# Split-precision attention and gated layers: which engine makes the low parts of the probabilities, and in what order the first and the last head pair run

**Profile.** The page is one execution under the profiler, slowest core; times in us unless marked ns, Lnnn a source line. Parts: engine busy times, 40 slices in busy tenths (PEclk is TensorE's granted clock), DMA queues, the critical chain, the costliest instruction groups (busy, mean ns, idle before and its releaser), DMA issues.

```text
span 1291.0 us, 26235 instructions
## 1 busy us (share of the span) xinstructions
PE 1279.6 (99%) x10980; PEld 1152.0 (89%) x10980; DVE 604.9 (47%) x904; ACT 588.9 (46%) x1081; POOL 364.6 (28%) x312
## 2 busy tenths in 40 slices
PE   8999999999999999999999999999999999999999
PEld 6999999999999999888888888888988888888888
DVE  6788788888887878443212111111156222222222
ACT  3777777777777776743322222222245212121111
POOL 4566766666666666510000000000000000000000
PEclk9999999999999999999999999999999999999999
DMA  4222222222222211021000000001052000000001
GB/s 141 66 69 64 71 75 74 75 74 75 75 74 74 75 56 38 20 67 49 17 1 1 1 1 1 1 1 49 2 180 98 1 1 34 1 33 1 33 5 46
DMA packets 26007, 58.60 MB, mean 45 GB/s; under 512 B 7200, under 2 KB 8736, under 8 KB 25888
## 3 DMA queue, kind: packets, MB, share of 16 engines
q1 hardware_dynamic: 25888, 56.91, 13.9%
HBM read 52.04 MB, written 4.79 MB: 44 GB/s over the span
## 4 chain that ended last, share of the span: by engine, by line
PE 97%; DVE 1%; POOL 0%; DMA 0%; issue 0%; ACT 0%; SPq 0%; POOLq 0%; DVEq 0%; ACTq 0%
PE psum L945 19%; PE psum L946 19%; PE psum L947 19%; PE psum L1021 18%; PE psum L962 10%; PE psum L998 9%; PE psum L1000 3%; DVE mx L734 1%; PE psum L973 1%; DMA kraw<-in_kT 0%; POOL pL L464 0%; POOL kL L450 0%; ACT pH L554 0%; PE psum L1031 0%; POOL qsum L492 0%
## 5 line engine op out<-in xcount | busy, mean ns | idle before, releaser
L734 DVE TENSOR_REDUCE mx<-psum 128x2 f32<-128x768 f32 x240 | 228.5, 957 | 72.0 <-PE psum L962 69.8
L554 ACT ACTIVATE pH<-psum 128x576 fp32r<-128x576 f32 x288 | 187.9, 653 | 145.6 <-PE psum L1000 142.7
L464 POOL TENSOR_TENSOR pL<-pF,pH 128x576 fp32r<-128x576 f32 x111 | 158.3, 1426 | 148.2 <-ACT pF L561 148.1
L876 DVE TENSOR_TENSOR gL<-gF,gH 128x512 fp32r<-128x512 f32 (+1 forms) x80 | 52.2, 653 | 310.3 <-ACT gH L636 310.3
L1021 PE MATMUL psum<-pH,vH 64*128 64x288 f32 x1152 | 187.9, 297 | 1.9 <-POOL pL L464 0.9
L1021 PE MATMUL psum<-pH,vL 64*128 64x288 f32 x1152 | 185.6, 292 | 0.0
L1021 PE MATMUL psum<-pL,vH 64*128 64x288 f32 x1152 | 185.4, 292 | 0.0
L633 ACT ACTIVATE gF<-psum 128x512 f32<-128x512 f32 (+1 forms) x80 | 44.4, 556 | 269.8 <-PE psum L947 269.8
L768 DVE TENSOR_TENSOR pL<-psum,pH 128x576 fp32r<-128x576 f32 x177 | 132.8, 750 | 35.1 <-ACT psum L563 35.1
L1021 PEld LDWEIGHTS psum<-pH,vH 64*128 64x128 f32 x1152 | 123.5, 185 | 4.4 <-POOL pL L464 1.6
L1021 PEld LDWEIGHTS psum<-pH,vL 64*128 64x128 f32 x1152 | 123.9, 185 | 0.0
(11 more groups left out here) (104 smaller groups left out, 2799.0 us busy)
## 6 DMA issues: line engine op xcount, KB each, us to landing
vraw<-in_v SPq DMA_DIRECT2D x16, 576.0 KB, 4.6
qraw<-in_qT SPq DMA_DIRECT2D x15, 576.0 KB, 5.0
kraw<-in_kT SPq DMA_DIRECT2D x15, 576.0 KB, 3.8
rsums<-recips SPq DMA_DIRECT2D x32, 144.0 KB, 3.1
wstage<-in_w_in SPq DMA_DIRECT2D x16, 256.0 KB, 4.6
fstage<-in_w3T SPq DMA_DIRECT2D x8, 512.0 KB, 4.7
w12stage<-in_w SPq DMA_DIRECT2D x8, 512.0 KB, 4.7
outT<-oS SPq DMA_DIRECT2D x4, 1024.0 KB, 4.2
```

The lines of the kernel that those rows point to most:

```text
L464: pool.tensor_tensor(pL[r][:], pF[pool_order(n) % 2][:], pH[r][:].bitcast(F32), ALU.subtract).then_inc(pL_pool, 1)
L554: act.activation(pH[r][:], scores, ACT.Exp, scale=SCALE).then_inc(pH_ready, 1)
L734: dve.tensor_reduce(mx[:, qt, :, kb], bank[:, :, 0:KW], AX.X, ALU.max).then_inc(max_taken, 1)
L876: dve.tensor_tensor(gL[r][:, w], gF[:, w], gH[r][:, w].bitcast(F32), ALU.subtract).then_inc(gL_ready, 1)
```

**Starting point.**

| what | value |
|---|---|
| median of 3 runs | 1292.6 us |
| profiled execution, its own time | 1292.74 us |
| its span | 1291.0 us |
| granted TensorE clock | 1.0 throughout |
| TensorE busy | 1279.6 us, 99% |
| VectorE, ScalarE, GpSimd busy | 604.9, 588.9, 364.6 us |
| share of TensorE in the chain of waits | 97% |
| TensorE's listed waits for low parts from GpSimd | 0.9 us in 3 times, all in the last pair |
| first key block's low part on VectorE | from 5.52 us, for 0.55 us |
| transfer of the reciprocals, issue to landing | 3.1 us median |
| pair's unit, with a block of scores for the maxima | about 1.85 us |

**Computes.**

```python
def attn(q, k, v):                  # q, k, v: (4, 8, 1152, 64) float32
    q_pool = q.reshape(B, H, S // 2, 2, D).mean(axis=3)      # 576 queries
    scores = D ** -0.5 * q_pool @ k.T
    attn = exp(scores - scores.max(-1)); attn /= attn.sum(-1) + 1e-9
    return attn @ v
x = attn(q, k, v) as (2304, 512)    # tokens x (heads, head_dim)
h = x @ w_in;  x = (h * sigmoid(h)) @ w_out                  # w_in (512, 2048), w_out (2048, 512)
a = x @ w1; b = x @ w2; out = ((a * b) @ w3) @ w_out2        # w1, w2 (512, 1024), w3 (1024, 1024), w_out2 (1024, 512)
```

**Change tried.** GpSimd makes the low parts of units 1, 2, 5, 7, 10, 11, 15 and 16 of the first 15 pairs, instead of 1, 4, 7, 10, 13, 15 and 16 of all 16. In the last pair VectorE makes all of them, and ScalarE writes the full exponentials to the two SBUF buffers, so that the scores' bank is free once these are written. GpSimd's other work is put in another order, with the first half of `normalize` ahead of the low part of unit 10. At the start the third key block is loaded and split ahead of the second query half, and 16 filler slots stand ahead of the first scores instead of 22. In the first pair the block of unit 2 moves behind `score_t`. Two casts of `v` move by a unit on VectorE, the even halves of the negated maxima are placed with one copy instead of two, and the next pair's `v` is loaded after the reciprocals are spread.

```diff
--- before.py
+++ after.py
@@ -60,7 +60,7 @@
     ITEMS = len(ITEM)
     ITEM_STEP = {17: 0, 0: 1, **{s: s for s in range(2, 10)}, **{s: s - 1 for s in range(11, 16)}}
     BLOCK_AT = {17: 10, 0: 10, 2: 0, **{s: s + 1 for s in range(3, 10)}, 11: 0, **{s: s - 8 for s in range(12, 16)}}
-    POOL_UNITS = (1, 4, 7, 10, 13, 15, 16)
+    POOL_UNITS = (1, 2, 5, 7, 10, 11, 15, 16)
     RING = 4
     assert NC == 9 and Q <= 1024 and KW <= 512 and ITEMS == QT * KB == 15
 
@@ -109,7 +109,7 @@
             kL = [sb(f"kL{j}", [S], F32R, st) for j in range(2)]
             qH = [sb(f"qH{j}", [QPAD], F32R, st) for j in range(2)]
             qL = [sb(f"qL{j}", [QPAD], F32R, st) for j in range(2)]
-            mrow = [sb(f"mrow{j}", [Q], F32R, st) for j in range(2)]
+            mrow = [sb(f"mrow{j}", [QPAD], F32R, st) for j in range(2)]
             vH = sb("vH", [NC, 3, D], F32R, st)
             vL = sb("vL", [NC, 3, D], F32R, st)
             pF = [sb(f"pF{r}", [2, HALF], F32, st) for r in range(2)]
@@ -269,16 +269,23 @@
 
             return slice(0, min(TILE, TOK - t * TILE))
 
-        LO_POOL = len(POOL_UNITS) * PAIRS - 1
+        LO_POOL = len(POOL_UNITS) * (PAIRS - 1)
+        LAST = UNITS * (PAIRS - 1)
         LO_DVE = ALL - LO_POOL
 
         def by_pool(n):
 
-            return n % UNITS in POOL_UNITS and n != ALL - 2
+            return n < LAST and n % UNITS in POOL_UNITS
 
         def pool_order(n):
 
-            return n // UNITS * len(POOL_UNITS) + sum(1 for u in POOL_UNITS if u < n % UNITS) - (n == ALL - 1)
+            if n >= LAST:
+                return LO_POOL
+            return n // UNITS * len(POOL_UNITS) + sum(1 for u in POOL_UNITS if u < n % UNITS)
+
+        IN_SBUF = [n for n in range(ALL) if by_pool(n) or n >= LAST]
+        SLOT = {n: i % 2 for i, n in enumerate(IN_SBUF)}
+        SLOT_BEFORE = {n: IN_SBUF[i - 2] for i, n in enumerate(IN_SBUF) if i >= 2}
 
         def lo_done(n):
 
@@ -366,8 +373,8 @@
             first_q(0)
             first_k(0)
             first_k(1)
+            first_k(2)
             first_q(1)
-            first_k(2)
             sp.dma_start(consts[:], consts_in).then_inc(consts_loaded, 16)
             load_v(0)
             load_q(1)
@@ -381,10 +388,10 @@
                     load_k(p + 2)
                 if p > 0:
                     pack_sums(p - 1)
+                if p > 0:
+                    spread_rsums(p - 1)
                 if p + 1 < PAIRS:
                     load_v(p + 1)
-                if p > 0:
-                    spread_rsums(p - 1)
 
             sp.wait_ge(winL_ready, PAIRS)
             for c in range(C1):
@@ -461,7 +468,7 @@
                 pool.wait_ge(pH_ready, n + 1)
                 need(pool, pv_done, 2 * (n - RING + 1))
                 r = n % RING
-                pool.tensor_tensor(pL[r][:], pF[pool_order(n) % 2][:], pH[r][:].bitcast(F32), ALU.subtract
+                pool.tensor_tensor(pL[r][:], pF[SLOT[n]][:], pH[r][:].bitcast(F32), ALU.subtract
                                    ).then_inc(pL_pool, 1)
 
             def w_lo(i):
@@ -488,10 +495,10 @@
             pool.memset(vH[:, :, 1, :].bitcast(F32), 1.0).then_inc(const_ready, 1)
             pool.wait_ge(kL_ready, 1)
             k_lo(0, 1)
+            k_lo(0, 2)
             pool.wait_ge(q_first[1], 16)
             pool.tensor_tensor(qsum[:, qhalf(1)], qraw[:, 0, qhalf(1)], qraw[:, 1, qhalf(1)], ALU.add
                                ).then_inc(q_summed, 1)
-            k_lo(0, 2)
             pool.wait_ge(qL_ready, 1)
             q_lo(0, 1)
             v_lo(0, 0)
@@ -501,39 +508,44 @@
             v_lo(0, 1)
             k_lo(1, 1)
 
-            for p in range(PAIRS):
-                first, more, more2 = p == 0, p + 1 < PAIRS, p + 2 < PAIRS
+            for p in range(PAIRS - 1):
+                first, more2 = p == 0, p + 2 < PAIRS
                 n = UNITS * p
-                if more:
-                    k_lo(p + 1, 2)
+                k_lo(p + 1, 2)
                 p_lo(n + 1)
+                p_lo(n + 2)
                 if not first:
                     v_lo(p, 1)
-                if more:
-                    q_lo(p + 1, 1)
-                p_lo(n + 4)
+                q_lo(p + 1, 1)
+                p_lo(n + 5)
                 v_lo(p, 2)
                 if more2:
                     sum_q(p + 2)
                 p_lo(n + 7)
                 w_lo(p)
-                p_lo(n + 10)
                 if more2:
                     q_lo(p + 2, 0)
                 if not first:
-                    normalize(p - 1, 1, (qL_ready, 2 * (p + 2) + 1) if more2 else lo_done(n + 10))
+                    normalize(p - 1, 1, (qL_ready, 2 * (p + 2) + 1) if more2 else (winL_ready, p + 1))
+                p_lo(n + 10)
+                p_lo(n + 11)
+                if not first:
                     normalize(p - 1, 0, (normalized, 2 * p - 1))
-                p_lo(n + 13)
                 if more2:
                     k_lo(p + 2, 0)
                 p_lo(n + 15)
-                if by_pool(n + 16):
-                    p_lo(n + 16)
-                if more:
-                    v_lo(p + 1, 0)
+                p_lo(n + 16)
+                v_lo(p + 1, 0)
                 if more2:
                     k_lo(p + 2, 1)
-            normalize(PAIRS - 1, 1, lo_done(ALL - 3))
+
+            p = PAIRS - 1
+            v_lo(p, 1)
+            v_lo(p, 2)
+            w_lo(p)
+            normalize(p - 1, 1, (winL_ready, PAIRS))
+            normalize(p - 1, 0, (normalized, 2 * p - 1))
+            normalize(PAIRS - 1, 1, (normalized, 2 * p))
             normalize(PAIRS - 1, 0, (normalized, 2 * PAIRS - 1))
 
 
@@ -556,9 +568,10 @@
                     place_even(between)
                 if n % NC == 1 and n > NC:
                     take_o((n - NC) // UNITS, (n - NC) // NC % 2)
-                if by_pool(n):
-                    need(act, pL_pool, pool_order(n) - 1)
-                    act.activation(pF[pool_order(n) % 2][:], scores, ACT.Exp, scale=SCALE).then_inc(pF_ready, 1)
+                if n in SLOT:
+                    if n in SLOT_BEFORE:
+                        act.wait_ge(*lo_done(SLOT_BEFORE[n]))
+                    act.activation(pF[SLOT[n]][:], scores, ACT.Exp, scale=SCALE).then_inc(pF_ready, 1)
                 else:
                     act.activation(scores, scores, ACT.Exp, scale=SCALE).then_inc(pF_ready, 1)
 
@@ -566,10 +579,8 @@
 
                 act.wait_ge(m_turned, 2 * (p + 1))
                 need(act, st_scored, 2 * UNITS * (p - 1))
-                last = Q // P * P
-                act.copy(mrow[p % 2][:, 0:last].rearrange("p (t e d) -> p t e d", e=2, d=D)[:, :, 0, :],
-                         pairbank[0][:, 0, 0:last // 2].rearrange("p (t d) -> p t d", d=D)).then_inc(m_placed_even, 1)
-                act.copy(mrow[p % 2][:, last:Q], pairbank[0][:, 0, last // 2:last // 2 + D]).then_inc(m_placed_even, 1)
+                act.copy(mrow[p % 2][:].rearrange("p (t e d) -> p t e d", e=2, d=D)[:, :, 0, :],
+                         pairbank[0][:, 0, 0:QT * D].rearrange("p (t d) -> p t d", d=D)).then_inc(m_placed_even, 1)
 
             def q_hi(p, a):
                 act.wait_ge(*((q_first_summed, 1) if (p, a) == (0, 0) else (q_summed, p + 1)))
@@ -589,8 +600,8 @@
             q_hi(0, 0)
             k_hi(0, 0)
             k_hi(0, 1)
+            k_hi(0, 2)
             q_hi(0, 1)
-            k_hi(0, 2)
             act.wait_ge(consts_loaded, 16)
             act.copy(identR[:], consts[:, 0, :]).then_inc(const_ready, 1)
             act.copy(selR[:], consts[:, 1, :]).then_inc(const_ready, 1)
@@ -765,7 +776,8 @@
                 dve.wait_ge(pF_ready, n + 1)
                 dve.wait_ge(pH_ready, n + 1)
                 need(dve, pv_done, 2 * (n - RING + 1))
-                dve.tensor_tensor(pL[r][:], stbank[n % 2], pH[r][:].bitcast(F32), ALU.subtract).then_inc(pL_dve, 1)
+                exact = pF[SLOT[n]][:] if n in SLOT else stbank[n % 2]
+                dve.tensor_tensor(pL[r][:], exact, pH[r][:].bitcast(F32), ALU.subtract).then_inc(pL_dve, 1)
 
             def w_hi(i):
                 dve.wait_ge(wstage_loaded, 16 * (i + 1))
@@ -819,14 +831,14 @@
                         take_o(p, 0)
                     if u == 16 and more:
                         reduce_max(p + 1)
+                    if u == LAG + 1 and not first:
+                        v_hi(p, 1)
                     if n > 0 and not by_pool(n - 1):
                         p_lo(n - 1)
                     if u == 16 and more:
                         negate_hi(p + 1)
                         negate_lo(p + 1)
-                    if u == 2 and not first:
-                        v_hi(p, 1)
-                    if u == 5:
+                    if u == 6:
                         v_hi(p, 2)
                     if u == 5 and not first:
                         guard_sums(p - 1)
@@ -985,10 +997,10 @@
 
                 n, a, c, j = UNITS * p + u, u // NC, u % NC, p % 2
```

(10 more changed lines are left out.)

**Estimate beforehand.** The prediction took TensorE to bound the kernel, busy for 1279.6 of 1291.0 us. Its terms, 0.9 + 0.5 + 1.3 + 1.4 - 0.5 = 3.6 us less, led from 1292.6 to 1289.0 us, range 1284.8 to 1292.7.

**Effect.** Change in run time: -0.83%.

The changed kernel took 1282.31 us (median; 1281.82 to 1282.74), the kernel before in the same comparison 1292.82 us. The ratio is 0.9917, with a 95% interval from 0.9906 to 0.9928: 10.5 us less, where 3.6 us were forecast. The profiled execution took 1281.82 us, its span is 1279.7 us, and the mean granted clock is 1.00 as before.

The account below looks back on a forecast made before the run.

Parts of the forecast that it names:

- moving low parts: Middle of the attention: moving them from VectorE to GpSimd buys little, as TensorE's matmuls follow with almost no gap.
- one low part less where a reduction came late: Pairs 1 to 14, VectorE: TensorE no longer pauses behind that reduction; 0.1 us a pair, 1.4 us less.
- The charge for the multiplication ahead of unit 10's low part: GpSimd, ahead of unit 10: the multiplication by the reciprocals delays that low part; 0.04 us a pair, 0.5 us more.
- a tie: Unit 10: its low part ends near 213.7 us, just when TensorE wants it, at 213.72.
- the prediction's strongest way to slower: Unit 10's low part 0.5 us late in 14 pairs: 7 us lost, 1295.5 us; slower by over 0.2%: chance 0.11.
- Fewer fillers and the third key block sooner: Start: first scores begin about 0.4 us sooner and the reductions' 0.53 us idle goes; 0.9 us less.
- the moved block: First pair, behind unit 2's scores: four score steps of 0.13 run inside a 1.14 us wait; 0.5 us less.
- The last pair: VectorE makes each low part in 0.76 us where GpSimd took 1.42; scores wait for ScalarE alone; 1.3 us less.

**Why the prediction was wrong: the right side, a third of the size.**

**Main cause.** 8.5 of the 11.3 us that the span lost (10.5 us in the medians) lie in pairs 1 to 14, 0.61 us a pair. There TensorE had paused three times a pair because the reduction of a block of scores started late on VectorE, behind the low part of unit 2, the low part of unit 11 or a value cast, and the next block of scores uses the same PSUM banks. With the sharing of the low parts and the two casts put back into the changed kernel, pairs 1 to 14 took 7.9 us longer and the whole 1290.7 us, against 1282.3; with these two parts and the new order of the loads alone in the kernel before, it took 1285.0 us, against 1292.5.

**The step that failed.** The prediction said that in the middle of the attention the matmuls follow one another with almost no gap, so that moving low parts buys little there, and put 0.1 us a pair on it; it measured 0.61. The mechanism was named (one low part less where a reduction came late), but at one place only, by a guess from one row, and the value casts got no term at all. It took TensorE's listed waits and its 99% for the absence of pauses. Ends of matmuls are modelled, and pauses of 0.1 to 0.2 us vanish in them. The trace of before held the numbers: steps of 2.08, 1.98 and 2.12 us from units 3, 4 and 13 beside 1.85 us for an even one, 0.6 us a pair. The missed terms are these three: the cast of the second value piece moved behind a reduction (0.17 us a pair; put back alone, with the third piece's cast, the kernel took 1285.3 us), unit 2 off VectorE (0.13 us) and unit 11 off it (0.28 us). They hang together: with the old sharing of the low parts, the moved casts made the kernel 1.7 us slower and not faster, since the second piece's cast then stands with unit 2's low part ahead of one reduction (step of 2.11 us) and the third piece's comes later than GpSimd wants it. A last 0.06 us is at the turn of the maxima, where one copy took the place of two.

**The charge for the multiplication ahead of unit 10's low part** was 0.04 us a pair, and the step there did grow by 0.02. That the two are near is luck, as the reason given was not the right one. The prediction let the reciprocals land as late as before, and so saw a tie. In the changed kernel they are spread at 199.90 us in the pair where the kernel before has 207.28, and with unit 10 at 205.83 instead of 210.26 that is 3.0 us sooner. This comes from the queue's new order, a part of the change that the prediction never priced. Without it the prediction's strongest way to slower (this low part late in every pair, 7 us) did happen, at 20 us: the sharing and the casts alone took 1312.8 us, with 23.1 us of waits for that low part. In three of those pairs the granted clock of TensorE also fell to half for 3.4 us soon after such a wait, which lengthened the steps behind it by 4 us in the profiled execution.

**The start and the first pair.** Fewer fillers and the third key block sooner were put at 0.9 us and the moved block at 0.5 us. The profile shows 0.99 us to the first transposed scores. In pair 0 the first five steps took 9.62 instead of 10.06 us, 0.44 us less; the other 0.37 us of that pair's gain lie in its later steps, most of it in the one from unit 13 (2.12 to 1.84 us). Both sizes held in that profile, but the second is not the moved block's alone: with that block moved and the old sharing of the low parts the five steps took 9.61 us too, and with the new sharing and the block unmoved 9.66 us. Either edit takes the same pause away. The reductions of the first maxima now run without a break:

```profile
6.98 13.06 DVE L745 TENSOR_REDUCE mx<-psum 128x2 f32<-128x768 f32 x15 [0.92 <-PE psum L974]
```

This 1 us is not there in every execution. Six profiled kernels have this start; in two of them the transposed scores began at 23.8 us all the same, and there TensorE got its full clock (2.4 GHz) only at 10.2 and 9.7 us, against 4.3 to 6.0 us in the other four. In both the fillers had run until 5.3 us and TensorE had then waited 0.9 and 1.0 us for the first key block, 0.8 us in the changed kernel. One of the two, around the rise:

```profile
9.09 0.52 PE L973 MATMUL psum<-kH,qL 64*128 64x384 f32 x2
9.41 0.46 PE L973 MATMUL psum<-kH,qH 64*128 64x384 f32 x2
9.71 0.34 PE L973 MATMUL psum<-kL,qH 64*128 64x384 f32 x2
9.88 0.33 PE L973 MATMUL psum<-kH,qL 64*128 64x384 f32 x2
```

The 384-column matmuls start 0.32 us apart until then and 0.17 us afterwards, so the first reductions come every 0.96 instead of 0.87 us. With the 22 filler slots of before the full clock came at 6.1 to 6.6 us in three profiles; whether the shorter filler is what makes the late rise possible is not shown. The prediction had no term for it.

**The last pair** was put at 1.3 us, with each low part at 0.76 us on VectorE, and gave 0.98. Fourteen of the eighteen did take 0.76 us, from SBUF as from PSUM. The four that started while GpSimd worked in SBUF took 1.02 to 1.76 us, and for the longest TensorE waited 0.60 us:

```profile
529.85 1.44 POOL L485 TENSOR_TENSOR xT<-tmpA,rsums 64x576 f32<-64x576 f32 x1 [0.17 <-POOL xT L485]
...
531.96 0.41 PE L1033 MATMUL psum<-pH,vH 64*128 64x288 f32 x2 [0.60 <-DVE pL L780]
```

The step there, from unit 12, took 2.19 us, 0.3 more than before the change. No wait for a low part of GpSimd is left in the list of TensorE's waits:

```profile
PE psum L974 <- DVE mx L745: 1.4, 3, 0.6
PE psum L1043 <- POOL pH L490: 1.1, 1, 1.1
PE psum L985 <- DVE mneg L762: 0.9, 1, 0.9
PE psum L974 <- DVE kL L811: 0.8, 1, 0.8
PE psum L1033 <- DVE pL L780: 0.6, 1, 0.6
PE psum L1033 <- ACT tmpB L559: 0.5, 2, 0.2
```

Against the forecast of 3.6 us the start gave 0.1 us more, the first pair 0.3 more, the last pair 0.3 less, and pairs 1 to 14 gave 7.6 more (8.5 against 1.4 - 0.5): together the 11.3 us of the spans.

**Not the count.** With unit 5 back on VectorE, which then makes as many low parts as before the change, a middle pair took 32.80 us, and 32.69 us once the third value piece's cast stood ahead of that low part, against 32.65 us in the changed kernel and 33.26 us before. What matters is whether a low part stands ahead of a reduction that TensorE needs soon.

The Trainium skill, "Perfetto Trace Analysis", section "Matmuls", advises that independent groups of matmuls rotate through different PSUM banks, so that emptying one overlaps the next group. The trace agrees with the reason: where the one pair of banks was emptied late, the next block started 0.14 us behind the end of the reduction. More banks for the blocks were not tried here.

**What to carry to other kernels.**

When the bounding engine shows 99% and hardly a wait, follow one fixed instruction from round to round: rounds that do the same work and take 2.1 instead of 1.85 us are pauses that neither the busy share nor the list of waits tells. On a helper engine, order the work by who needs it soonest, the one that frees the only buffer first; which work stands ahead counts for more than how much there is. When work is put ahead of a transfer's consumer, price the queue that feeds it too: the same edit was worth 7.5 us less or 20 us more, depending on whether the next load of `v` or the transfers of the reciprocals were issued first.

**What the runs showed of the hardware.**

A VectorE instruction that works within SBUF can be held until GpSimd's instruction beside it has ended. The weights' cast (128x512, float32 to the rounded format) took 0.42 us when GpSimd did nothing beside it. When it started within a low part of GpSimd it ended 0.28 to 0.29 us after that low part's end, whenever it had started, in all fifteen such casts of each profile: 1.06 us in the kernel before, 1.09 in the changed one, 1.37 where the low part had started only 0.35 us ahead. In the changed kernel with unit 5 on VectorE:

```profile
203.11 1.44 POOL L471 TENSOR_TENSOR pL<-pF,pH 128x576 fp32r<-128x576 f32 x1
...
203.47 1.37 DVE L783 CAST winH<-wstage 128x512 fp32r<-128x512 f32 x1
```

The low part ends at 204.55 us, the cast at 204.84. The profile books all of that hold as VectorE's busy time. The low parts that VectorE made from two operands in SBUF in the last pair show the same: the four that started within an instruction of GpSimd ended 0.61 to 0.62 us after it. Of the 150 with one operand in PSUM none took more than 0.76 us, though 130 of them ran beside an instruction of GpSimd.

Not every copy within SBUF is held. The value casts (128x384) took 0.54 to 0.55 us in every profile, within a low part of GpSimd too, as in the changed kernel:

```profile
197.39 1.43 POOL L471 TENSOR_TENSOR pL<-pF,pH 128x576 fp32r<-128x576 f32 x1 [1.30 <-ACT pF L574]
197.79 0.54 DVE L738 CAST vH<-vraw 128x384 fp32r<-128x384 f32 x1
```

The Trainium skill, "SBUF — State Buffer", section "SBUF: two separate sides", calls the port pair that VectorE and GpSimd share an exclusive lock, which a GpSimd instruction, or one of VectorE in a two-port mode or with two inputs in SBUF, holds for its whole length. The trace agrees for the subtractions with two inputs in SBUF (1.02 to 1.76 us) and with one in PSUM (0.76 us); the weights' cast was held and the value cast was not, and why the two differ is not shown.
